# Turning the later slot tiles of a mixture of experts by transposing DMAs instead of on TensorE

**Profiler page.** How to read it: one execution, slowest core, us unless ns; L and a number is a source line. 1 busy time by engine, 2 the same in 40 slices (tenths; PEclk the granted TensorE clock), 3 DMA queues, 4 the chain that set the end, 5 groups by cost and what they waited for, 6 DMA issues and landing times.

```text
span 411.0 us, 8076 instructions
## 1 busy us (share of the span) xinstructions
PE 398.7 (97%) x2713; PEld 320.0 (78%) x2714; DVE 266.4 (65%) x454; ACT 220.0 (54%) x461; POOL 92.2 (22%) x132
## 2 busy tenths in 40 slices
PE   6899998999999999999999999999999999999996
PEld 2677777467888888888888878888887788888885
DVE  4799898789745436272216497787777877656262
ACT  1688997723737337374318585365545763434150
POOL 1697870121112001111030003810104212000110
PEclk9999999999999999999999999999999999999999
DMA  8996453443989941619140006521105213130042
GB/s 285 413 347 223 159 178 104 132 177 97 378 277 395 370 196 54 226 51 328 55 128 26 2 1 231 153 53 26 26 0 104 69 37 50 51 53 26 26 129 102
DMA packets 36286, 58.95 MB, mean 143 GB/s; under 512 B 20000, under 2 KB 20384, under 8 KB 36000
## 3 DMA queue, kind: packets, MB, share of 16 engines
q1 hardware_dynamic: 32384, 48.59, 35.7%
q0 software_dynamic: 2000, 6.56, 5.5%
q10 hardware_dynamic: 1872, 3.41, 2.2%
HBM read 40.46 MB, written 13.63 MB: 132 GB/s over the span
## 4 chain that ended last, share of the span: by engine, by line
PE 82%; DVE 7%; DMA 4%; ACT 3%; issue 3%; DVEq 1%; POOL 0%; SPq 0%; ACTq 0%; POOLq 0%
PE ps L1678 15%; PE ps L1680 15%; PE ps L1679 15%; PE ps L1825 8%; PE ps L1827 8%; PE ps L1826 8%; PE ps L1702 2%; DMA xin<-xd,slot_list 2%; PE ps L1537 2%; PE ps L1508 2%; DMA kfull<-k_full 2%; PE ps L1518 2%; PE ps L1673 1%; PE ps L1725 1%; DVE s L1024 1%
## 5 line engine op out<-in xcount | busy, mean ns | idle before, releaser
L1825 PE MATMUL ps<-z_h,mix_h 128*128 128x512 f32 x144 | 56.2, 390 | 0.0
L1827 PE MATMUL ps<-z_h,mix_l 128*128 128x512 f32 x144 | 56.0, 389 | 0.0
L1826 PE MATMUL ps<-z_l,mix_h 128*128 128x512 f32 x144 | 56.0, 389 | 0.0
L785 ACT ACTIVATE p<-s,nmax 128x120 f32<-128x120 f32 x96 | 36.5, 385 | 12.8 <-DVE nmax L1030 12.8
L1678 PE MATMUL ps<-w_h,hT_h 128*128 128x512 f32 x104 | 42.0, 404 | 0.4 <-DVE w_l L1163 0.3
L1163 DVE TENSOR_TENSOR w_l<-w_raw,w_h (+1 forms) x32 | 37.5, 1217 | 7.0 <-ACT w_h L836 7.0
L1680 PE MATMUL ps<-w_l,hT_h 128*128 128x512 f32 x104 | 40.7, 391 | 0.0
L1679 PE MATMUL ps<-w_h,hT_l 128*128 128x512 f32 x104 | 40.5, 390 | 0.0
L1678 PE MATMUL ps<-w_h,xT_h 128*128 128x512 f32 x96 | 38.5, 401 | 0.0
L1680 PE MATMUL ps<-w_l,xT_h 128*128 128x512 f32 x96 | 37.5, 390 | 0.0
L1679 PE MATMUL ps<-w_h,xT_l 128*128 128x512 f32 x96 | 37.4, 390 | 0.0
(11 more groups left out here) (276 smaller groups left out, 896.5 us busy)
## 6 DMA issues: line engine op xcount, KB each, us to landing
w_raw<-w SPq DMA_DIRECT2D x32, 512.0 KB, 5.6
mix_raw<-mix SPq DMA_DIRECT2D x6, 768.0 KB, 5.8
kfull<-k_full SPq DMA_DIRECT2D x8, 400.0 KB, 6.6
q_all<-q_t SPq DMA_DIRECT2D x6, 512.0 KB, 7.5
vpad<-v_pad SPq DMA_DIRECT2D x4, 768.0 KB, 8.6
xd<-x_sb SPq DMA_DIRECT2D x12, 256.0 KB, 2.7
ys<-y_sb ACTq DMA_DIRECT2D x12, 256.0 KB, 2.0
out<-o SPq DMA_DIRECT2D x11, 256.0 KB, 2.0
```

Of the source, the lines that this page charges most:

```text
L785: e = act.activation(p_sb[s][:, n // PAIRS, n % PAIRS, :], s_sb[s][:, n, :], ACT.Exp, bias=nmax[s][:, n:n + 1], accum_out=rsum[s][:, n, 0:1])
L1825: pe.matmul(ps[:, i, :], w_h, zh, start=(jb == 0 and m == 0), stop=False)
L1826: pe.matmul(ps[:, i, :], w_h, zl, start=False, stop=False)
L1827: mm = pe.matmul(ps[:, i, :], w_l, zh, start=False, stop=(jb == TPB - 1 and m == 1))
```

**Timings so far.**

| | before |
|---|---|
| median of 3 runs | 413.31 us (412.63 to 414.74) |
| profiled execution, its own time | 413.06 us |
| its span | 411.0 us |
| TensorE matmuls busy | 398.7 us, 97% |
| VectorE, ScalarE, GpSimd busy | 266.4, 220.0, 92.2 us |
| L1678 product matmuls with hT_h / xT_h | 104 / 96, 42.0 / 38.5 us |
| chain that ended last: PE, DVE, DMA, ACT | 82%, 7%, 4%, 3% |

**Reference program.**

```python
# attention (2 batches, 8 heads, 768 tokens, head size 64) -> x: (2, 768, 512)
# e = expert of each token (its own argmax, or that of the token before it)
h = np.maximum(x[b, s] @ w1[e], 0.0)          # w1[e]: 512 x 1024
out[b, s] = p[e] * (h @ w2[e])                # w2[e]: 1024 x 512
# mixing stage
theta = x @ w_theta
zr, zi = x * np.cos(theta), x * np.sin(theta)
y = einsum('ts,bsd->btd', w_tok_r, zr) + einsum('ts,bsd->btd', w_tok_i, zi)
u = x + y
return u + np.maximum(u @ w_ch, 0.0)
```

**Patch.** Slot tiles from number 7 on take the way by DMA: GpSimd splits `xin` into halves, ScalarE issues the transposing DMA of the next tile behind the rounding of the former one, and joins the planes in `xT_raw` before it rounds them. The planes lie in the memory of the last unit of the mixing matrices, and the two units of step 8 move behind the turning of x2 tiles 0 and 1. The gathers of x2 wait for the last join, since one uses the same memory. The four semaphores for the keys of batch 1 become one. GpSimd's split of u tile 1 waits for the low part of z tile 6 (`zl_done` at 7; tiles count from 0).

```diff
--- before.py
+++ after.py
...
 NS_MIN = B * S // P
+FIRST_TURNED = 7
 PER = 2
...
         xT_h = sb("xT_h", [P, KD, P], f32r)
+        xT_raw = nc.alloc_sbuf_tensor_at("xT_raw", [P, KD, P], f32, offset=at[0])
         half1 = nc.alloc_sbuf_tensor_at("half1", [P, 2, DM], u16, offset=at[0])
...
         r_ol = nc.alloc_sbuf_tensor_at("r_ol", [P, NT, P], fp16, offset=high + 8 * DM * 4)
+        xin_plane = nc.alloc_sbuf_tensor_at("xin_plane", [P, 2 * KD, P], u16, offset=high + (NU - 1) * DM * 4)
         mix_l = sb("mix_l", [P, NU, DM], f32r)
         x2_1 = nc.alloc_sbuf_tensor_at("x2_1", [P, DM], f32, offset=at[0])
+        xin_half = nc.alloc_sbuf_tensor_at("xin_half", [P, 2, DM], u16, offset=at[0])
         at[0] += DM * 4
...
         const_in, rconst_in, wg_in = sem("const_in"), sem("rconst_in"), sem("wg_in")
-        kfull_in = [[sem(f"kfull_in{b}{a}") for a in range(PAIRS)] for b in range(B)]
+        kfull_in = [sem(f"kfull_in0{a}") for a in range(PAIRS)]
+        kfull_next = sem("kfull_next")
         q_in = [sem(f"q_in{n}") for n in range(3)]
...
                 for a in range(PAIRS):
-                    sp.dma_start(kfull_sb[b][:, a, :], kfull_d[b, :, a, :]).then_inc(kfull_in[b][a], 16)
+                    sp.dma_start(kfull_sb[b][:, a, :], kfull_d[b, :, a, :]).then_inc(kfull_next if b else kfull_in[a], 16)
 
             load_keys(0)
             load_q(0)
             sp.dma_start(const[:, 0:C_UT], const_d[:, 0:C_UT]).then_inc(const_in, 16)
-            sp.wait_ge(kfull_in[0][1], 16)
+            sp.wait_ge(kfull_in[1], 16)
             load_v(0)
...
             stored = pool.snap(n3 * 16 + 48)
-            with pool.Fori(4, n3 + 3) as t:
+            def split_slots(t):
+                pool.wait_ge(xin_in, t * 16 + 16)
+                if not isinstance(t, int):
+                    pool.sem_inc(passed_pool, 1)
+                pool.tensor_copy(xin_half[:, :, :], xin[:, :].bitcast(u16).rearrange("p (c h) -> p h c", h=2)).then_inc(slots_split, 1)
+
+            with pool.Fori(4, FIRST_TURNED) as t:
                 pool.wait_ge(xTf_ready, t)
                 pool.sem_inc(passed_pool, 1)
                 load_slots(t)
+            pool.wait_ge(xTf_ready, FIRST_TURNED)
+            pool.tensor_copy(slot_now[:, :], slot_list[:, FIRST_TURNED:FIRST_TURNED + 1]).then_inc(now_set, 1)
+            pool.wait_ge(now_set, FIRST_TURNED - 3)
+            load_slots(FIRST_TURNED)
+            split_slots(FIRST_TURNED)
+            with pool.Fori(FIRST_TURNED + 1, n3 + 3) as t:
+                pool.wait_ge(slots_split, t - FIRST_TURNED)
+                pool.sem_inc(passed_pool, 1)
+                load_slots(t)
+                pool.wait_ge(slots_turned, t * 16 - 16)
+                pool.sem_inc(passed_pool, 1)
+                split_slots(t)
+            all_joined = pool.snap(n3 + 3)
             def gather(j):
...
             pool.wait_ge(y_stored, first_stored)
+            pool.sem_inc(passed_pool, 1)
+            pool.wait_ge(slots_joined, all_joined)
             pool.sem_inc(passed_pool, 1)
...
                 pool.wait_ge(x2_done if kind == "x" else u_done, j + 1)
+                if (kind, j) == ("u", 1):
+                    pool.wait_ge(zl_done, TPB + 1)
                 pool.tensor_copy(half_sb[k % 2][:, :, :], x2(j).bitcast(u16).rearrange("p (c h) -> p h c", h=2)).then_inc(halves_set, 1)
...
                 act.activation(xT_h[:, :, :], ps[:, B_XTF, :].rearrange("p (a k) -> p a k", k=P), ACT.Copy).then_inc(xTf_h, 1)
+
+            def turn_slots(t):
+                act.wait_ge(slots_split, t - (FIRST_TURNED - 1))
+                act.wait_ge(slots_joined, t)
+                act.sem_inc(passed_act, 1)
+                act.dma_start_transpose(out=xin_plane[:, :, :], in_=xin_half[:, :, :].rearrange("p h c -> p (h c)")).then_inc(slots_turned, 16)
+
+            def xT_round(t):
+                act.wait_ge(slots_turned, t * 16)
+                act.activation(xT_raw[:, :, :].rearrange("p k n -> p (k n)").bitcast(u16).rearrange("p (k n h) -> p h k n", k=KD, h=2),
+                               xin_plane[:, :, :].rearrange("p (h k) n -> p h k n", h=2), ACT.Copy).then_inc(slots_joined, 1)
+                act.wait_ge(slots_joined, t + 1)
+                act.activation(xT_h[:, :, :], xT_raw[:, :, :], ACT.Copy).then_inc(xTf_h, 1)
 
...
 
-            def slot_tile(t, units=False):
+            act.sem_inc(slots_joined, FIRST_TURNED)
+            act.sem_inc(slots_turned, 16 * (FIRST_TURNED - 1))
+
+            def slot_tile(t, units=False, turned=True, more=True):
                 hT_copy(t)
                 split(t, w2_raw, w2_h, w2_in, w2_hi)
                 relu(t + 1)
-                xT_copy(t + 2)
+                if turned:
+                    xT_round(t + 2)
+                    if more:
+                        turn_slots(t + 3)
+                else:
+                    xT_copy(t + 2)
                 split(t + 2, w1_raw, w1_h, w1_in, w1_hi)
...
             with act.Fori(2, EARLY) as t:
-                slot_tile(t, units=True)
+                slot_tile(t, units=True, turned=False)
             n3 = act.value_load(table[0:1, N_TILES, 0:1], min_val=NS_MIN - 3, max_val=NS - 3)
             act.wait_ge(raw_in[1], NU // 2 // MIX * 16)
             act.wait_ge(zeros_in, 32)
-            with act.Fori(EARLY, UNITS) as t:
+            with act.Fori(EARLY, FIRST_TURNED - 2) as t:
+                slot_tile(t, units=True, turned=False)
+            turn_slots(FIRST_TURNED)
+            with act.Fori(FIRST_TURNED - 2, UNITS - 1) as t:
                 slot_tile(t, units=True)
             known = [(place_of(n3 + i), is_new(n3 + i)) for i in (1, 2)]
             w1_last = act.snap(known[1][0] * STEPS + 2 * STEPS)
-            with act.Fori(UNITS, n3 + 1) as t:
+            with act.Fori(UNITS - 1, n3) as t:
                 slot_tile(t)
+            slot_tile(n3, more=False)
 
...
             turned(1)
+            for n in range((UNITS - 1) * PER, NU):
+                unit(n)
             relu(end)
...
                 for a in pairs:
-                    dve.wait_ge(kfull_in[b][a], 16)
+                    if b:
+                        dve.wait_ge(kfull_next, PAIRS * 16)
+                    else:
+                        dve.wait_ge(kfull_in[a], 16)
                     dve.tensor_reduce(out=kmax[:, b * PAIRS + a, :],
...
 
-            def slot_tile(t, units=False):
+            def xT_rest(t):
+                dve.wait_ge(xTf_h, t + 1)
+                dve.tensor_tensor(xT_l[:, :, :], xT_raw[:, :, :], xT_h[:, :, :].bitcast(f32), ALU.subtract).then_inc(xTf_taken, 1)
+
+            def slot_tile(t, units=False, turned=True):
                 hT_copy(t)
                 split(t, w2_raw, w2_h, w2_l, w2_hi, w2_split)
-                xT_copy(t + 2)
+                if turned:
+                    xT_rest(t + 2)
+                else:
+                    xT_copy(t + 2)
                 split(t + 2, w1_raw, w1_h, w1_l, w1_hi, w1_split)
...
             with dve.Fori(2, EARLY) as t:
-                slot_tile(t, units=True)
+                slot_tile(t, units=True, turned=False)
             chosen()
-            with dve.Fori(EARLY, UNITS) as t:
+            with dve.Fori(EARLY, FIRST_TURNED - 2) as t:
+                slot_tile(t, units=True, turned=False)
+            with dve.Fori(FIRST_TURNED - 2, UNITS - 1) as t:
                 slot_tile(t, units=True)
             n3 = dve.value_load(table[0:1, N_TILES, 0:1], min_val=NS_MIN - 3, max_val=NS - 3)
             last = dve.snap(n3 + 4)
             known = [(place_of(n3 + i), is_new(n3 + i)) for i in (1, 2)]
-            with dve.Fori(UNITS, n3 + 1) as t:
+            with dve.Fori(UNITS - 1, n3 + 1) as t:
                 slot_tile(t)
...
             turned(1)
+            for n in range((UNITS - 1) * PER, NU):
+                unit(n)
             angle_first(0, 0)
...
 
-            def slot_tile(t):
+            def slot_tile(t, turned=True):
                 transpose_h(t)
                 product1(t + 1, place_of(t + 1))
-                transpose_slots(t + 2)
+                if not turned:
+                    transpose_slots(t + 2)
                 product2(t, place_of(t))
...
 
-            with pe.Fori(2, n3 + 1) as t:
+            with pe.Fori(2, FIRST_TURNED - 2) as t:
+                slot_tile(t, turned=False)
+            with pe.Fori(FIRST_TURNED - 2, n3 + 1) as t:
                 slot_tile(t)
```

More of the change, by code:

```diff
@@ L361, in program @@
         xTf_ready, xTf_taken = sem("xTf_ready"), sem("xTf_taken")
+        slots_split, slots_turned, slots_joined = sem("slots_split"), sem("slots_turned"), sem("slots_joined")
         m1_done, m2_done = sem("m1_done"), sem("m2_done")
@@ L620, in key_window @@
                     pool.wait_ge(scores_ready, g - 1)
-                if g in (0, TPB):
+                if g == 0:
                     for a in range(PAIRS):
-                        pool.wait_ge(kfull_in[b][a], 16)
```

(3 more changed lines are left out.)

**After the run.** New time over old: 1.012, so slower.

The changed kernel takes 417.8 us (median of 4 runs, 416.39 to 419.0) beside 412.97 us for the kernel before (412.0 to 414.74): 1.012 times as long, 95% interval 1.0101 to 1.0138. It is 4.8 us slower. The profiled execution has a span of 416.5 us, 5.5 more than before.

The account below looks back on a forecast made before the run. The prediction took TensorE to bound the kernel where the change acts. From 413.3 us it took off 2.4 for the removed transposes and added 0.5 of waiting, forecasting 411.4 us, range 409.9 to 413.6.

Parts of the forecast that it names:

- TensorE bounds the stage: Where the change acts, TensorE's matmuls are busy 97% of the span, so work removed from its stream should shorten the kernel.
- 2.2 to 2.6 us from the six tiles: Slot transposes removed from tile 7 on: TensorE gives back 0.36 us per tile, about 2.2 us in six, perhaps 2.6.
- That should be hidden: Turned tiles: the 1.36 us join and 1.24 us DMA issue fit ScalarE's idle 2.8 us or more in most tiles.
- Tight in the last tile, 0.5 us: Last tile: ScalarE idles only 0.27 us behind weight rounding; the chain to x2's second scaling runs later, 0.5 us of waiting.
- The DMA has a whole tile to land: Each transposing DMA is issued about 12 us before it is needed and lands in 2.7 us, so it should be hidden.
- The small edits at zero: Mix units moved to the tail, split waiting for z's low part, joined key semaphore: zero together, within 0.5 us.
- The other side, 415.5 us: ScalarE 2.6 us later per turned tile holds up hT or w1 over 1 us in three tiles, and x2; slower: 0.09.

**Why the prediction was wrong.**

It said 411.4 us, within 409.9 to 413.6; the kernel took 417.8.

**The main cause.** Each issue of a DMA stands in ScalarE's program between the relu and the rounding of w1, with the join of the planes ahead of it. In tile 7, which has a new expert, ScalarE idles 2.55 us there: 0.8 us for the rest of the issue (1.28 us in all, the start of it beneath the copy of xT) and 1.7 us for reads of the expert table that could only begin behind it. With the join of 1.36 us this starts the rounding 3.9 us later than before, at 160.60 instead of 156.73 us (0.2 us of it were there at the relu). VectorE's first subtraction behind it took 0.75 us more than usual, beside GpSimd's new split. TensorE then waits 2.47 us and, in the profiled execution, runs eight matmuls at half clock (1.6 us). Another 0.7 us at a new w2 follow, and 1.6 us at hT_l, where ScalarE, late already, also idles 3.65 us at the boundary between two of its loops, reading the table again; the kernel before idled 3.29 us at its boundary, a step later, and TensorE did not wait for it. With the DMAs left out and all else kept the kernel took 411.98 us, beside 412.58 before; with copies of 1.96 us on ScalarE in the place of each, and no DMA, it took 419.51.

**TensorE bounds the stage.** Right. Its waits in the expert stage were 0.3 us, and the transposes left out of the kernel before made it 1.7 us faster.

**2.2 to 2.6 us from the six tiles.** The right mechanism: between the last product ahead of the place and the first behind it the step fell from 0.59 to 0.23 us. The size was perhaps a little large: 1.7 us was measured, 0.8 to 2.8 by the interval.

**"That should be hidden".** This is the step that failed. The prediction set the new work of a turned tile, join and issue, against ScalarE's idle time of 2.8 us or more "in most tiles" and priced the waits in all tiles but the last at nothing; they came to 4.8 us (3.2 for w_l and 1.6 for hT_l), with 1.6 us at the low clock. The idle time lies ahead of the relu (3.71 us in the step in question) and of y's copy, where ScalarE waits for TensorE. The new work was put between the relu and w1's rounding, where in tile 7 only 0.32 us was idle and a chain to TensorE began. Most of the loss sits in that tile: with tile 8 as the first turned one the kernel took 414.28 us. The issue was also priced as its own length of 1.24 us on SyncE; on ScalarE it took 1.28, but the idle gap was 2.55, with the reads behind it.

**Tight in the last tile, 0.5 us.** The wait of TensorE for x2's scaling was 0.3 us. The prediction looked for the trouble at the end and left out the middle.

**The DMA has a whole tile to land.** True for the changed kernel, and no proof of safety: ScalarE never waited for a plane there, although one landed after 9.4 us. With the join ahead of the relu, a landing of 17.6 us beside 3 MB of weight loads cost TensorE 6.7 us, and that kernel took 417.84.

**The small edits at zero.** Right: alone in the kernel before they gave 1.0004 times its time.

**The other side, 415.5 us.** The mechanism given there, ScalarE 2.6 us later in each turned tile and w1 and hT held up in the tiles with a new expert, is what happened. It was held for unlikely. It counted 2.6 us of delay, join and issue alone; in tile 7 it was 3.9, and the lower clock came on top.

**What was still to be had.** With the join ahead of the relu, the issue behind compute that is already queued, and the loads of w2 and w_theta behind the transposing DMAs, the kernel took 409.8 us, 3.0 less than before (0.9916 to 0.9958 times). The transposes left out alone gave 1.7 us (0.9932 to 0.998); the intervals overlap, so whether the 1.3 us between them are real, and where they would come from, is open.

**What to carry to other kernels.**

Idle time of an engine is only worth what lies ahead of the instruction in question: before work is put on an engine with room to spare, read the gap at that very place, in the iteration with the most other work. A DMA issue holds an engine's sequencer, and with it the register reads behind it; put it behind long instructions that are already queued, and not ahead of work that another engine waits for. A small transfer that something waits for should be issued, and have landed, before the megabytes that can come later.

**What was not expected of the hardware.**

- The sequencer of ScalarE runs ahead of its engine. In the kernel whose DMA issue stands behind w1's rounding and the mix units in the program, the issue began at 157.46 us, beneath the four roundings of w1 (156.92 to 160.83), and no gap opened. Ahead of the rounding the same issue of 1.28 us left ScalarE idle for 2.55 us.
- A transposing DMA landed 2.8 us after its issue on quiet DMA engines, 9.4 beside loads in the changed kernel, 13.6 beside 2 MB and 17.6 beside 3 MB of them. Beside it the loads were slower: 220 to 227 GB/s at a full share, where 411 GB/s was moved without it. Its packets are small: the six DMAs brought 8208 - 1872 = 6336 packets and 4.98 - 3.41 = 1.57 MB to the queue, some 250 bytes each.
- After an idle stretch of 2.47 us TensorE kept its clock for 1.3 us of matmuls, and then ran 3.4 us at half of it while it was busy. The fall does not come in every execution: in the kernel that holds back only w_theta's load, where TensorE waits 2.8 us once, four of ten runs have a mean granted clock of 1.0 (411.16 to 412.78 us) and six 0.995 or 0.996 (413.35 to 414.74 us). The times of one kernel then lie in two groups, and a median says which group had more runs.
- VectorE's four weight subtractions of tile 7 took 5.36 us in the changed kernel, where GpSimd's split ran beside the first of them (1.97 us for that one), and 4.63 us where no split did.
